# First three attention steps: the values' products split from the state's, reordered, with the PSUM banks dealt anew

**Trace summary.** One profiled execution on the slowest core, in us unless ns is written; L12 is line 12 of the kernel. 1 busy time (PEld: TensorE's weight loads), 2 busy tenths in 40 slices (PEclk: granted clock), 3 DMA queues, 4 the chain that ended last, 5 costly groups with the idle time before them and its releaser, 6 DMA issues.

```text
span 1358.1 us, 33187 instructions
## 1 busy us (share of the span) xinstructions
PE 1342.4 (99%) x12834; PEld 1243.5 (92%) x12834; DVE 851.9 (63%) x1362; ACT 738.1 (54%) x1502; POOL 966.2 (71%) x925
## 2 busy tenths in 40 slices
PE   7999999999999999999999999999999999999999
PEld 6898999999999999998999999999999999999998
DVE  8886656465664656245666666757675666666666
ACT  5655555464555545346555565555655555555552
POOL 6775645464555557388898989887987887877772
PEclk9999999999999999999999999999999999999999
DMA  9431312223131221002101010101030101011001
GB/s 331 128 113 57 113 57 92 78 74 96 57 112 58 92 71 44 13 13 70 37 24 47 24 47 23 47 23 46 24 116 24 47 25 46 24 35 34 23 12 70
DMA packets 42424, 83.72 MB, mean 62 GB/s; under 512 B 5824, under 2 KB 31168, under 8 KB 42304
## 3 DMA queue, kind: packets, MB, share of 16 engines
q1 hardware_dynamic: 42304, 82.01, 18.8%
HBM read 77.28 MB, written 4.72 MB: 60 GB/s over the span
## 4 chain that ended last, share of the span: by engine, by line
PE 93%; DVE 3%; issue 1%; ACT 1%; POOL 1%; DMA 1%; SPq 0%; DVEq 0%; ACTq 0%; POOLq 0%
PE PS L930 30%; PE PS L919 25%; PE PS L825 21%; PE PS L835 11%; PE PS L759 2%; PE PS L792 1%; PE PS L788 1%; DVE KQ L1259 1%; PE PS L771 1%; PE PS L776 0%; PE PS L806 0%; PE PS L801 0%; PE PS L763 0%; ACT QX L1029 0%; DMA KQ<-in_qka 0%
## 5 line engine op out<-in xcount | busy, mean ns | idle before, releaser
L1545 DVE SCALAR_TENSOR_TENSOR acc<-PS,prob,acc 128x384 f32<-128x384 f32 x360 | 221.6, 616 | 208.4 <-PE PS L930 208.4
L1029 ACT ACTIVATE QX<-KQ 48x256 f32<-48x256 f32 x288 | 120.9, 420 | 97.4 <-DVE KQ L1259 81.6
L1161 ACT ACTIVATE mixed<-PS 128x512 f32<-128x512 f32 x192 | 112.7, 589 | 89.8 <-PE PS L919 89.0
L1259 DVE TENSOR_TENSOR KQ<-KQ,TOT 112x512 f32<-112x512 f32 (+1 forms) x126 | 124.6, 1010 | 34.0 <-PE PS L771 18.1
L1386 DVE TENSOR_TENSOR hid<-PS,hid 128x384 f32<-128x384 f32 x96 | 53.2, 554 | 116.9 <-PE PS L825 104.3
L1189 ACT ACTIVATE mixed<-mixed 128x512 f32<-128x512 f32 x192 | 118.4, 617 | 0.0
L1629 POOL TENSOR_TENSOR hs1l<-hid,hs1h 128x384 fp32r<-128x384 f32 x48 | 56.9, 1186 | 69.8 <-ACT hs1h L1048 69.8
L1629 POOL TENSOR_TENSOR hs0l<-hid,hs0h 128x384 fp32r<-128x384 f32 x48 | 56.4, 1176 | 65.9 <-ACT hs0h L1048 65.9
L1188 ACT ACTIVATE H_1h<-mixed 128x512 fp32r<-128x512 f32 x32 | 20.3, 634 | 129.8 <-DVE mixed L1518 129.8
L1044 ACT ACTIVATE hid<-PS 128x384 f32<-128x384 f32 x96 | 47.2, 492 | 60.5 <-PE PS L825 55.7
L1596 POOL TENSOR_TENSOR row<-row 128x384 f32<-128x384 f32 x24 | 24.7, 1030 | 74.0 <-DMA V<-in_v 74.0
(11 more groups left out here) (536 smaller groups left out, 5002.8 us busy)
## 6 DMA issues: line engine op xcount, KB each, us to landing
row<-in_rows SPq DMA_DIRECT2D x24, 768.0 KB, 4.4
KQ<-in_qka SPq DMA_DIRECT2D x24, 672.0 KB, 4.8
rawA<-in_w SPq DMA_DIRECT2D x32, 384.0 KB, 3.0
rawB<-in_w SPq DMA_DIRECT2D x32, 384.0 KB, 3.2
V<-in_v SPq DMA_DIRECT2D x24, 384.0 KB, 4.9
out_y<-acc SPq DMA_DIRECT2D x24, 192.0 KB, 2.6
raw<-in_w_gate SPq DMA_DIRECT2D x3, 768.0 KB, 14.5
raw<-in_w_val SPq DMA_DIRECT2D x3, 768.0 KB, 12.4
```

The costliest lines, as they stand in the source:

```text
L1029: done = nc.scalar.activation(QX[p][rows, :, g, :].rearrange("d a (n t) -> d a n t", t=2 << level), right, ACT.Copy)
L1161: nc.scalar.activation(mixed[:, COPIED[g], :], PS[:, hidden_banks[HIDDEN[g]], :], ACT.Copy).then_inc(copied, 1)
L1259: dve.tensor_tensor(x, x, y, ALU.mult).then_inc(kq_ready[p], 1)
L1545: dve.scalar_tensor_tensor(out=to, in0=result, scalar=weight, in1=to, op0=ALU.mult, op1=ALU.add).then_inc(acc_ready, 1)
```

**Starting point.**

- time, median of 3 runs: 1359.69 us (1359.02 to 1360.17)
- the profiled execution: 1359.95 us, its span 1358.1 us
- TensorE busy (PE): 1342.4 us, 99% of the span
- VectorE (DVE), ScalarE (ACT), GpSimd (POOL) busy: 851.9, 738.1, 966.2 us
- TensorE busy by slices of 34 us: 7 tenths in the first slice, 9 tenths or more in the other 39
- chain that ended last: TensorE 93%, VectorE 3%, the rest 1% or less each

**Task.**

```python
for t in range(S):
    state = alpha[:, :, t, :, None] * state + einsum('bhd,bhe->bhde', k[:, :, t], v[:, :, t])
    y[:, :, t] = einsum('bhd,bhde->bhe', q[:, :, t], state)
...
gate = 1 / (1 + exp(-(x @ w_gate)));  x = (gate * (x @ w_val)) @ w_out      # 3072 x 384, inner 1536
...
for e in range(4):
    out += p[:, e:e + 1] * (maximum(x @ w1[e], 0) @ w2[e])                  # inner 1024
```

**Modification.** The output sum of a first-tile step is cut in two tasks: VALUES (the matrix times the values) and YOUT (the queries times the state, added in the same bank; for step 0, which has no state before it, nothing on TensorE). The list is dealt in another order, STATE before the output sums; all three y come before the first transposition. A third buffer, `ynat2`, takes y2. The banks are counted over the list without YOUT, and start at another bank. The first gate product of each tile reads the high parts first, and waits for the low parts only where it comes to them. ScalarE's list of weight pieces (`high_after`) is the same.

```diff
     if n == LEVELS:
-        FIRST += [(STATE, 0, 0), (TRK, 1, 0), (YOUT, 0, 0)]
-FIRST += [(STATE, 1, 0), (YOUT, 1, 0), (TRX, 0, 0), (YOUT, 2, 0), (TRX, 1, 0), (TRX, 2, 0), (TRK, 2, 0), (STATE, 2, 0)]
-FIRST_BANKS = (0, 1, 2, -2, -1)
+        FIRST += [(VALUES, 0, 0), (TRK, 1, 0), (STATE, 0, 0)]
+FIRST += [(STATE, 1, 0), (VALUES, 1, 0), (YOUT, 0, 0), (YOUT, 1, 0), (VALUES, 2, 0), (YOUT, 2, 0), (TRX, 0, 0), (TRX, 1, 0),
+          (TRX, 2, 0), (TRK, 2, 0), (STATE, 2, 0)]
+FIRST_BANKED = [task for task in FIRST if task[0] != YOUT]
+FIRST_BANKS = (2, -2, -1, 0, 1)
...
 def first_bank(n):
-    return FIRST_BANKS[n % len(FIRST_BANKS)] if n < len(FIRST) else n - len(FIRST)
+    return FIRST_BANKS[n % len(FIRST_BANKS)] if n < len(FIRST_BANKED) else n - len(FIRST_BANKED)
...
-            if kind == YOUT:
+            if kind in (YOUT, VALUES):
                 return y_ready, per_step(i, sc, 1, 1)
...
         def ynat_of(i, sc):
-            return ynat1 if is_first(i, sc) and sc == 1 else ynat
+            return (ynat, ynat1, ynat2)[sc] if is_first(i, sc) else ynat
...
-                before = before_in_bank(i, (kind, j, level), base)
+                before = before_in_bank(i, (kind, j, level), base) if base or kind != YOUT else None
...
+                elif kind == VALUES:
+                    pe.wait_ge(rect_kept[p], per_level(i, sc, LEVELS - MASKED - 1, LEVELS - MASKED))
+                    pe.wait_ge(*rows_landed(i, sc))
+                    for h in range(H):
+                        for mine in (slice(0, HC), slice(HC, C)):
+                            mm = pe.matmul(bank[mine, h * D:(h + 1) * D], AT[p][:, h, mine], V[p][:, 0, h * D:(h + 1) * D],
+                                           start=h == 0, stop=not chunk, skip_group_check=True)
+                    if not chunk:
+                        mm.then_inc(y_done, 1)
+                elif kind == YOUT and not base:
+                    if not chunk:
+                        return
+                    pe.wait_ge(kq_ready[p], per_level(i, sc, LEVELS - 1))
+                    pe.wait_ge(state_ready, per_state(i, sc, 0))
+                    for a in range(PAIRS):
+                        for mine in (slice(0, HC), slice(HC, C)):
+                            mm = pe.matmul(bank[mine, a * 2 * D:(a + 1) * 2 * D], KQ[p][0:R, 0, a, mine], state_of(i, sc - 1)[0:R, a, :],
+                                           start=False, stop=True, skip_group_check=True)
+                    mm.then_inc(y_done, 1)
...
+                    products = [(n, w, x) for n in range(KD) for w, x in SPLITS]
                     if f == 0 and kind == "gate":
                         pe.wait_ge(xh_ready, per_tile(i, tc, STEPS_T, STEPS_T))
-                        pe.wait_ge(xl_ready, per_tile(i, tc, STEPS_T, STEPS_T))
...
+                        products.sort(key=lambda product: product[2])
+                    for at, (n, w, x) in enumerate(products):
+                        if f == 0 and kind == "gate" and products[at - 1][2] == 0 and x == 1:
+                            pe.wait_ge(xl_ready, per_tile(i, tc, STEPS_T, STEPS_T))
...
                 elif kind == YOUT:
-                    wait_count(dve, trx_done, sc - 1 if is_first(i, sc) else per_step(i, sc, 1, 0))
+                    wait_count(dve, trx_done, 0 if is_first(i, sc) else per_step(i, sc, 1, 0))
```

More of the change, by code:

```diff
@@ L80 @@
 UNBANKED = (PREP, SCALE, NEAR)
+VALUES = "values"
 AHEAD = 3
@@ L173, in first_bank @@
 def first_bank(n):
-    return FIRST_BANKS[n % len(FIRST_BANKS)] if n < len(FIRST) else n - len(FIRST)
+    return FIRST_BANKS[n % len(FIRST_BANKS)] if n < len(FIRST_BANKED) else n - len(FIRST_BANKED)
 def bank_of(task, base):
     if base == 0:
-        return first_bank((FIRST + LEAD).index(task))
+        if task[0] == YOUT:
+            task = (VALUES, *task[1:])
+        return first_bank((FIRST_BANKED + LEAD).index(task))
     if task in SEQUENCE:
@@ L192, in before_in_bank @@
     if base == 0:
-        n = (FIRST + LEAD).index(task)
+        n = (FIRST_BANKED + LEAD).index(task)
         same = [m for m in range(n) if first_bank(m) == first_bank(n)]
-        return (FIRST + LEAD)[same[-1]] if same else None
+        return (FIRST_BANKED + LEAD)[same[-1]] if same else None
     n = SEQUENCE.index(task) - ATT_BANKS
@@ L198, in before_in_bank @@
         if n < 0 and base == STEPS_T and isinstance(i, int) and i == 0:
-            return (FIRST + LEAD)[n]
+            return (FIRST_BANKED + LEAD)[n]
         kind, j, level = SEQUENCE[n % len(SEQUENCE)]
@@ L387, in attention_moe_program @@
         ynat1 = sb("ynat1", [P, DM])
+        ynat2 = nc.alloc_sbuf_tensor_at("ynat2", [P, DM], F32, offset=last_third[0])
         def sb_at(name, shape, offset, dt=F32):
@@ L819, in group @@
                     wait_count(pe, sig_ready if kind == "gate" else h_ready, per_tile(i, tc, FC1, f))
+                    products = [(n, w, x) for n in range(KD) for w, x in SPLITS]
                     if f == 0 and kind == "gate":
                         pe.wait_ge(xh_ready, per_tile(i, tc, STEPS_T, STEPS_T))
-                        pe.wait_ge(xl_ready, per_tile(i, tc, STEPS_T, STEPS_T))
[L823 to L826, removed]
+                        products.sort(key=lambda product: product[2])
+                    for at, (n, w, x) in enumerate(products):
+                        if f == 0 and kind == "gate" and products[at - 1][2] == 0 and x == 1:
+                            pe.wait_ge(xl_ready, per_tile(i, tc, STEPS_T, STEPS_T))
+                        mm = pe.matmul(PS[:, bank, 0:T1], W[w][:, n, f * P:(f + 1) * P], xT[p][x][:, n, :],
+                                       start=at == 0, stop=at == len(products) - 1)
                     mm.then_inc(done, 1)
@@ L860, in _ @@
             for bank in (-2, -1):
-                last = [t for n, t in enumerate(FIRST) if first_bank(n) == bank][-1]
+                last = [t for n, t in enumerate(FIRST_BANKED) if first_bank(n) == bank][-1]
                 wait_count(pe, *kept(last[0], 0, *last[1:]))
```

**Outcome.** About level: a run takes 0.23% more time than it did.

| | before | after |
|---|---|---|
| time, median of 12 runs each | 1359.87 us (1358.68 to 1360.62) | 1363.01 us (1361.22 to 1363.63) |
| ratio, with its 95% interval | | 1.0023 [1.0016, 1.0031] |
| profiled execution and its span | 1359.95, 1358.1 us | 1363.10, 1361.2 us |
| mean granted clock | 1.000 | 0.999 in the profiled run; 1.000 in one run of twelve |

What follows compares the result with a forecast made beforehand. TensorE, busy 99%, was taken as the bound: about 1.2 us gained by the split, more lost to y0's bank and the weight piece, so the gate ends 2.0 us later: 1361.8 us, range 1359.8 to 1364.5 us.

Steps and rivals of the forecast that it cites:

- within 0.2%: Whole kernel: time within 0.2% of before, chance 62%; faster by over 0.2% had 3%, slower by over 0.2% 35%.
- The bank wait: TensorE before step 1's values' products: waits for VectorE to add y0, ready at about 39.35 us, idling some 2.3 us.
- The products behind the wait: TensorE after y0's sum: two values' products of 1 us and two state products of 0.5 us, ending at 42.45 us.
- the fall of the clock: First gate and value products: longer idle stretches lower TensorE's granted clock, doubling some 2 us of them: about 1364 us.
- what counts is when the first gate product starts and ends: TensorE, busy 99% of the span: gate starts at 45.95 and ends at 47.65 us, 2.0 us later than before.
- by as much: VectorE's preparation of the next step moves as much as the gate, 2.0 us, so little is made up.
- a piece of weights: ScalarE after the first transposition: converts for 1.48 us, formerly hidden; now the other two transpositions wait behind it.

**Why the prediction was right in its range, and where its path was wrong.**

The prediction was 1361.8 us, with a range of 1359.8 to 1364.5 us; the kernel took 1363.01 us against 1359.87 us before, a ratio of 1.0023 [1.0016, 1.0031]. The range held it. The forecast slowdown was 2.1 us, the measured one 3.1 us. The chances leaned to "within 0.2%" (62%), and the measured ratio lies a little above that.

**The main cause is a new wait for a PSUM bank.** Counted over the new list, step 1's values' products get the bank in which step 0's output sum, y0, lies, and VectorE adds y0 only after the last level and the second state. In the trace of the changed kernel TensorE stands idle 2.10 us before these products (37.0 to 39.1 us). With y0 added earlier by VectorE, and nothing else undone, the kernel took 1360.57 us, a ratio to before of 1.0005 [0.9996, 1.0014]: 2.4 of the 3.1 us came back, and the rest can't be told from none.

**The bank wait was forecast and sized rightly.** The prediction read the bank from the code and y0's place from VectorE's list, and said 2.3 us of idle time; it was 2.10 us. Its sum adds 0.1 us twice that its rows don't give (they make 39.23 us for y0 and not 39.35, and 3.0 us from there 42.35 and not 42.45); y0's sum ended at 39.07 us.

**The products behind the wait were sized too low.** The prediction gave 3.0 us to two groups of values' products and two of the state's; they took 4.8 us (39.12 to 43.92 us). A small part is a misread row: its 0.5 us for queries times state is from a row of other products (the values by `Kn`, for the state itself); at the full clock a group of queries times state took 0.78 us from start to start (43.14 to 43.92 us). The larger part is the clock. TensorE's granted clock was 0.50 from 39 to 42 us, right behind the idle stretch, and the first group took 1.75 us, the third, with the clock back, 0.97 us. The prediction named the fall of the clock as its way to a clearer slowdown, but put it later, on the gate products, which ran at the full clock. The Trainium skill, TensorE: Matmul & The Clock Gate, "HAM oscillation — how this bites in real kernels", says that a stretch without products can bring the clock down, so that the next products start slow; the trace agrees with the order of the two, though the waits that this section tells of are longer than the 2.10 us here. Filling the idle time with useless products kept the clock at 1.00 and the four groups at 3.3 us, but the kernel still took 1362.56 us, 1.0023 [1.0014, 1.0033] of before: the wait itself, and not the clock, holds most of the loss. What the clock adds, the runs don't resolve.

**The step that fails as it stands is "what counts is when the first gate product starts and ends".** It was read from TensorE's busy share of 99%; VectorE's preparation of step 3 was to move "by as much", with no wait named that ties it. In the changed kernel the gate did count: it starts 3.36 us later (47.27 us), and the first sigmoid behind it is 3.33 us later. But it doesn't count alone. The prediction added 1.48 us for a piece of weights that ScalarE now converts between the first and the second transposition. That wait is in the trace (TensorE stood 1.55 us before the gate), yet with the piece converted earlier the gate started 0.96 us sooner and the kernel took 1362.76 us, not told apart from the changed kernel. What also sets the pace is VectorE's preparation of step 3, at 47.71 us against 44.24 us before, since later work of the dense network stands behind it in VectorE's list. It follows the last low part, and it needs a load of queries and keys. That load goes into the buffer that y1's products read, so it is issued when these products end: at 42.42 us, against 39.02 us before. In the changed kernel it landed at about 47.3 us, just before VectorE came to it, and no engine waited for it; with the piece out of the way it landed at 48.05 us, and VectorE waited 1.23 us for it.

With both the piece and y0 early, the gate started at 43.09 us, before that of the kernel before, and TensorE then idled 1.35 us behind VectorE's wait of 2.47 us for the load; the time, 1360.33 us, was not told apart from that with y0 early alone. With useless products before the gate besides, so that it started at 45.76 us, preparation began at 45.75 instead of 46.07 us and the 13th sigmoid (the first of the second tile) came at 124.2 us in both; the time was 1361.15 us, which leaves open whether a part of the gate's delay is felt. And with the load held back in the kernel before, its gate left in place, the kernel took 1363.28 us, 1.0029 [1.0018, 1.0039] of its own before, though partly by a bank wait of 2.39 us, and a fall of the clock behind it, that the changed kernel lacks at that place. How the loss divides between the two paths in the changed kernel is not shown.

**That the number came near is partly luck.** The gate was 3.36 us late and not 2.0, and that the end is late by nearly as much, 3.1 us, isn't one delay carried through: by the 13th sigmoid the kernel was 2.0 us behind. From there to the end it lost 1.1 us more. One place of it: at 166.66 us GpSimd got a load of values, in the kernel before at 163.21 us, and TensorE then waited 0.54 us for GpSimd where it had not waited before. From GpSimd's and TensorE's timelines of the changed kernel:

```profile
166.66 1.01 POOL L1623 TENSOR_TENSOR row<-row 128x384 f32<-128x384 f32 x1 [5.68 <-DMA V<-in_v]
```

```profile
171.50 0.41 PE L862 MATMUL PS<-hs0h,WOh 128*128 128x384 f32 x1 [0.54 <-POOL hs0l L1656]
```

What these later waits depend on stays open: they differ from one profiled execution to the next, and each kernel has one. In the one with y0 early the kernel was 0.6 us behind at the 13th sigmoid and 3.3 us at the end; it took 1363.30 us, the slowest of its eleven executions.

**What to carry to other kernels.**

When a list of tasks is reordered, go through every task's buffer again: who held it before, and where in its own list the engine that frees it now comes to that. A high busy share of one engine doesn't make the first product of its next stage the only thing to time: look for what else the moved work releases, here a load that takes some 5 us and stands in front of the rest of another engine's list. An edit that makes a stage start earlier is worth something only if the other inputs of the work behind it come earlier too.

**What the runs showed of the hardware that was not expected.**

- TensorE's last instruction before the 2.10 us wait of the changed kernel ended at 37.02 us; the granted clock was 0.93 from 38 to 39 us and 0.50 from 39 to 42 us. In the profiled execution with y0 early, the wait was 0.90 us and ended at 37.49 us; the clock was 0.81 from 38 to 39 us and 0.50 from 39 to 42 us, though TensorE was at work again. With both y0 and the weight piece early the wait was 1.00 us, and the clock stayed at 1.00.
- The same load of queries and keys took 4.7 to 6.5 us from issue to landing in the profiled executions. A load of values in the third tile, issued at 158.28 us before and at 159.41 us with the idle time filled, released GpSimd at 163.21 and at 166.15 us, 4.9 and 6.7 us later.
